# Routing of a mixture of experts: keys in twelve rows, slot one-hots on another engine, gates in a list of their own

**Profile.** The page is one execution under the profiler, slowest core; times in us unless marked ns, Lnnn a source line. Parts: engine busy times, 40 slices in busy tenths (PEclk is TensorE's granted clock), DMA queues, the critical chain, the costliest instruction groups (busy, mean ns, idle before and its releaser), DMA issues.

```text
span 268.2 us, 5876 instructions
## 1 busy us (share of the span) xinstructions
PE 247.6 (92%) x2097; PEld 186.8 (70%) x2098; DVE 177.9 (66%) x358; ACT 124.5 (46%) x187; POOL 70.6 (26%) x81
## 2 busy tenths in 40 slices
PE   5989989999999999866989999999999999999980
PEld 2677977989888898532469888888666666666550
DVE  6598989998989989778929989883323333323130
ACT  2236839869686794370015666652232332232310
POOL 7074307043070200010330322324223313320111
PEclk9999997999999999957599999999999999999997
DMA  6999578698998936976249883011010011110000
GB/s 140 264 229 311 152 257 287 197 376 204 325 282 261 314 69 216 329 224 237 49 112 357 325 242 127 33 56 34 30 39 29 10 34 33 33 26 24 7 26 21
DMA packets 14481, 42.37 MB, mean 158 GB/s; under 512 B 3827, under 2 KB 5933, under 8 KB 14458
## 3 DMA queue, kind: packets, MB, share of 16 engines
q1 hardware_dynamic: 12458, 37.54, 45.7%
q0 software_dynamic: 1824, 4.35, 5.3%
q10 hardware_dynamic: 176, 0.17, 0.3%
HBM read 38.50 MB, written 4.99 MB: 162 GB/s over the span
## 4 chain that ended last, share of the span: by engine, by line
PE 74%; DVE 8%; DMA 7%; issue 4%; SPq 3%; ACT 2%; POOL 0%; DVEq 0%; POOLq 0%; ACTq 0%
PE psU L1003 20%; PE psS L982 10%; PE psS L825 6%; PE psS L968 5%; PE psO L968 5%; DMA W<-in_qk 5%; PE psO L847 5%; PE psO L990 3%; PE psU L836 3%; PE psS L758 3%; PE psM L803 3%; PE psA L753 2%; DMA stage<-in_w 2%; PE psM L950 2%; PE psA L816 1%
## 5 line engine op out<-in xcount | busy, mean ns | idle before, releaser
L1003 PE MATMUL psU<-W,hidT 128*128 128x320 f16 (+1 forms) x384 | 54.8, 299 | 0.4 <-DVE hidT L1463 0.4
L1003 PEld LDWEIGHTS psU<-W,hidT 128*128 128x128 f16 x384 | 37.5, 98 | 14.7 <-issue 0.9
L536 POOL DMA_INDIRECT out<-rows,outid x16 | 16.2, 1010 | 73.7 <-DVE rows L1470 73.7
L982 PE MATMUL psS<-W,xT 128*128 x128 | 28.9, 379 | 0.0
L847 PEld LDWEIGHTS psO<-W,hidT 128*128 128x128 f32 x192 | 25.2, 192 | 2.1
L1447 DVE TENSOR_TENSOR xT<-psM,xT 128x384 f16<-128x384 f32 x15 | 8.4, 557 | 26.1 <-ACT xT L689 26.1
L491 POOL TENSOR_TENSOR W<-W 128x640 f32<-128x640 f32 x6 | 11.0, 1834 | 55.4 <-DMA W<-in_kvo 26.1
L825 PE MATMUL psS<-W 104*128 104x256 f32 x96 | 25.4, 400 | 0.0
L847 PE MATMUL psO<-W,hidT 128*128 128x41 f32 x192 | 23.5, 272 | 0.0
L982 PEld LDWEIGHTS psS<-W,xT 128*128 128x128 f16 x128 | 12.5, 98 | 13.6 <-issue 0.3
L825 PEld LDWEIGHTS psS<-W 104*128 104x128 f32 x96 | 18.4, 200 | 2.3
(11 more groups left out here) (196 smaller groups left out, 474.9 us busy)
## 6 DMA issues: line engine op xcount, KB each, us to landing
stage<-in_w SPq DMA_DIRECT2D x9, 640.0 KB, 5.0
stage<-in_w SPq DMA_DIRECT2D x11, 512.0 KB, 5.5
W<-in_kvo SPq DMA_DIRECT2D x5, 968.0 KB, 6.9
W<-in_w SPq DMA_DIRECT2D x8, 512.0 KB, 4.5
W<-in_w SPq DMA_DIRECT2D x6, 640.0 KB, 5.6
rows<-in_w SPq DMA_DIRECT2D x5, 512.0 KB, 4.5
W<-in_qk SPq DMA_DIRECT2D x6, 416.0 KB
x_rows<-rows SPq DMA_DIRECT2D x12, 192.0 KB, 6.5
```

The costliest lines, as they stand in the source:

```text
L536: pool.indirect_dma_start(out[:, :], bass.IndirectOffsetOnAxis(ap=outid[:], axis=0), ybuf, None, bounds_check=TOK - 1, oob_is_err=False).t ...
L982: last = mm(psS[:, half], x[:, k * P:(k + 1) * P], w, start=(n == 0), stop=(n == len(terms(t)) - 1))
L1003: last = mm(psU[:, 0:DM], h[:, k * P:(k + 1) * P], w, start=(k == 0 and n == 0), stop=(k == FC - 1 and n == 2))
```

**Starting point.**

| what | us |
|---|---|
| PE busy, DVE busy, ACT busy, POOL busy | 247.6, 177.9, 124.5, 70.6 |
| last x ready (DVE L1288 starts, takes) | 108.96, 0.82 |
| first transposes of the last x (PE L792) | 110.11 |
| second last logits kept before the transposes (DVE L1162) | 109.70 |
| last logits kept (DVE L1162) | 113.07, 0.17 |
| key ready (DVE L1365) | 115.06, 0.17 |
| six transposes of the keys (PE L922) | 115.29, 1.44 |
| six transposes of the codes (PE L927) | 119.61, 0.80 |
| codes in one-hots by expert (DVE L1385) | 121.01, 0.21 |
| gate value of each token (DVE L1387 to L1389) | 121.26 to 122.13 |
| warm-up gather lands, GpSimd's memset (POOL L505) | 122.12, 0.41 |
| placement products (PE L940) end | 129.86 |
| first row gather (POOL L526) | 131.12, 1.01 |
| transposes of the first tile (PE L950) | 136.24 |
| first up projection (PE L968) | 138.11 |

**Computes.**

```python
for t in range(S):                     # attention, per batch and head
    m_new = maximum(f[t] + m, i[t])
    C = exp(f[t] + m - m_new) * C + exp(i[t] - m_new) * outer(v[t], k[t])
    n = exp(f[t] + m - m_new) * n + exp(i[t] - m_new) * k[t]
    y[t] = sigmoid(o[t]) * (C @ q[t]) / maximum(abs(n @ q[t]), 1)
...
for s in range(S):                     # routing, per batch
    fresh_e = argmax(logits[b, s])
    e = fresh_e if s == 0 or local_gate[b, s] < 0.5 else prev_e
    prev_e = e
    p = softmax(logits[b, s])
    out[b, s] = p[e] * (relu(x[b, s] @ w1[e]) @ w2[e])
```

**Patch.** The keys are turned into twelve rows of 128 instead of two of 768; each row is scanned by itself, and the last code of every row is carried to the next rows by a small product and a scan over twelve values. The last x is made in two halves, one for each batch. GpSimd makes the one-hots of the slots, as soon as these are known. The gate values are written to a contiguous list in DRAM and gathered for each tile by GpSimd, three tiles at a time, with an index list that a second set of placement products makes. Filler counts and the place of the early weight splits on VectorE change, and rows of x lose their column 384.

```diff
...
-GAP = dict(x=5, lift=1, key=4, scan=5, code=1, place=10, gather=20, split=2, last=5)
+GAP = dict(x=1, lift=1, key=6, scan=4, code=4, place=18, gather=18, split=3, last=5)
...
+            pool.memset(ptile[:], 0.0).then_inc(s_zero, 1)
+            pool.wait_ge(s_zero, 4)
+            pool.wait_ge(s_rv, R_SLOT)
+            for n in range(NT):
+                pool.tensor_scalar(hot[:, n], iotab, rt["slot"][:, n:n + 1], None, ALU.is_equal).then_inc(s_hot, 1)
...
+            def gates_of(group):
+
+                for t in range(3 * group, min(3 * group + 3, TILES)):
+                    pool.indirect_dma_start(ptile[:, t:t + 1], None, gs[:, :],
+                                            bass.IndirectOffsetOnAxis(ap=gsrc[:, t:t + 1], axis=0),
+                                            bounds_check=TOK - 1, oob_is_err=False).then_inc(s_gate[group], 16)
+
+            gather(0)
+            pool.wait_ge(s_gate_perm, 1)
+            for t in range(1, 3):
                 gather(t)
+            pool.wait_ge(s_rv, R_GSRC)
+            pool.wait_ge(s_pw, 16)
+            gates_of(0)
             for t in range(E - 1):
                 gather(t + 3)
                 write(t)
+                if t + 1 < GROUPS:
+                    gates_of(t + 1)
             n3 = tile_count(pool)
             with pool.Fori(E - 1, TILES - 3) as t:
                 with pool.If(t < n3):
...
+                if x_of == NC - 1:
+                    pe.wait_ge(s_xb, b + 1)
...
-            psK = psA[0:2].rearrange("p a n -> p (a n)")
-            for c in range(NC):
-                last = nc.tensor.transpose(psK[:, c * P:(c + 1) * P], rt["key"][:, 2 * c:2 * c + 2], const("ident"))
-            last.then_inc(s_kt, 1)
+            nc.tensor.transpose(psA[0:NT, 0, 0:P], rt["key"], const("ident")).then_inc(s_kt, 1)
+
             idle(psS[:, 1], GAP["scan"])
             pe.wait_ge(s_rv, R_CODE)
-            for c in range(NC):
-                last = nc.tensor.transpose(psM[:, 2 * c:2 * c + 2], coder[:, c * P:(c + 1) * P],
-                                           const("ident")[0:2, 0:2])
-            last.then_inc(s_ct2, 1)
+            nc.tensor.transpose(psM[:, 0:NT], coder, const("ident")[0:NT, 0:NT])
+            mm(psM[:, 16:16 + NT], onesr, lastd, start=True, stop=True).then_inc(s_ct2, 1)
 
             idle(psS[:, 1], GAP["code"])
             pe.wait_ge(s_rv, R_OHB)
             mm(psO[:, 0, 0:E * NT], trib, ohb, start=True, stop=True)
...
+            def placed(out, ids):
+
+                for n in range(NT):
+                    pe.wait_ge(s_hot, n + 1)
+                    last = mm(out, hot[:, n], ids[:, n], start=(n == 0), stop=(n == NT - 1))
+                return last
...
+            pe.wait_ge(s_rv, R_NAMED)
+            placed(psU[:, 0:TILES], named).then_inc(s_inv_perm, 1)
+            pe.wait_ge(s_rv, R_GATE)
+            placed(psA[:, 1, 0:TILES], eqn).then_inc(s_gate_perm, 1)
...
+            def last_x():
+
+                dve.wait_ge(s_th, NC)
+                dve.wait_ge(s_tx, 2 * (NC - 1))
+                dve.wait_ge(s_xr, 4 * (NC - 1))
+                for b in range(B):
+                    at = slice(H * b, H * (b + 1))
+                    hn = obuf[:, at, 0:D]
+                    vv.tensor_tensor(hn, hn, rd[:, at, None].to_broadcast([P, H, D]), ALU.mult).then_inc(s_hn, 1)
+                    dve.wait_ge(s_hn, NC + b)
+                    vv.scalar_tensor_tensor(out=xw[:, b].rearrange("p (h d) -> p h d", d=D),
+                                            in0=th.rearrange("p (h d) -> p h d", h=BH)[:, at], scalar=1.0, in1=hn,
+                                            op0=ALU.add, op1=ALU.mult).then_inc(s_xb, 1)
+                dve.wait_ge(s_xb, B)
+                dve.sem_inc(s_x, 1)
...
+            dve.wait_ge(s_first, 1)
...
+            route(vv.tensor_tensor(ne("eq"), lg[:, :, 0:E], over_e("mx"), ALU.is_ge))
+            route(vv.tensor_tensor(ne("eq"), ne("eq"), dect, ALU.mult))
+            route(vv.tensor_reduce(rt["val"], ne("eq"), AX.X, ALU.max))
+
+            route(vv.scalar_tensor_tensor(out=rt["key"], in0=lg[:, :, E:E + 1].rearrange("p n a -> p (n a)"),
+                                          scalar=HALF_SIG, in1=rt["val"], op0=ALU.is_lt, op1=ALU.mult))
+            assert r[0] == R_KEY
             route(vv.tensor_tensor(ne("sub"), lg[:, :, 0:E], over_e("mx"), ALU.subtract))
...
+            route(vv.memset(rt["ones"], 1.0))
+            route(vv.memset(onesr, 1.0))
+            route(vv.memset(rt["ce"][:, 0:1], 0.0))
+
+            dve.wait_ge(s_kt, 1)
+            route(vv.tensor_scalar(keyz, psA[0:NT, 0, 0:P], 0.0, None, ALU.is_equal))
+            route(vv.tensor_tensor_scan(coder, keyz, psA[0:NT, 0, 0:P], 0.0, ALU.mult, ALU.add))
+            route(vv.tensor_scalar(batches(lastd), by_batch(const("ident")[0:NT, 0:NT]), coder[:, P - 1:P], None,
+                                   ALU.mult))
+            assert r[0] == R_CODE, r[0]
             dve.wait_ge(s_ra, 1)
             route(vv.tensor_reduce(rt["sum"], ne("exl"), AX.X, ALU.add))
             route(vv.tensor_scalar(rt["sum"], rt["sum"], 1e-9, None, ALU.add))
+
+            dve.wait_ge(s_ct2, 1)
+            lasts = psM[:, 16:16 + NT]
+            route(vv.tensor_scalar(rt["lz"], lasts, 0.0, None, ALU.is_equal))
+            route(vv.tensor_tensor_scan(rt["ce"][:, 1:NT + 1], rt["lz"], lasts, 0.0, ALU.mult, ALU.add))
+            route(vv.scalar_tensor_tensor(out=by_batch(rt["fill"]), in0=by_batch(psM[:, 0:NT]), scalar=0.0,
+                                          in1=batches(rt["ce"][:, 0:NT]), op0=ALU.is_equal, op1=ALU.mult))
+            route(vv.tensor_tensor(rt["code"], psM[:, 0:NT], rt["fill"], ALU.add))
+            route(vv.tensor_tensor(ohb.rearrange("p (e n) -> p e n", e=E), const("dec").rearrange("p (e n) -> p e n", e=E),
+                                   rt["code"][:, None, :].to_broadcast([P, E, NT]), ALU.is_equal))
+            assert r[0] == R_OHB, r[0]
             route(vv.reciprocal(rt["rs"], rt["sum"]))
...
-            dve.wait_ge(s_kt, 1)
-            psK = psA[0:2].rearrange("p a n -> p (a n)")[:, 0:S]
-            route(vv.tensor_scalar(keyz, psK, 0.0, None, ALU.is_equal))
-            route(vv.tensor_tensor_scan(coder, keyz, psK, 0.0, ALU.mult, ALU.add))
-            assert r[0] == R_CODE, r[0]
-            route(vv.memset(rt["ones"], 1.0))
-            dve.wait_ge(s_ct2, 1)
-            route(vv.tensor_copy(rt["code"], psM[:, 0:NT]))
-            route(vv.tensor_tensor(en("oh"), const("dec").rearrange("p (e n) -> p e n", e=E),
-                                   rt["code"][:, None, :].to_broadcast([P, E, NT]), ALU.is_equal))
-            route(vv.tensor_copy(ohb, rt["oh"]))
-            assert r[0] == R_OHB, r[0]
-            route(vv.tensor_tensor(by_tile("pe"), ne("exl"), by_tile("oh"), ALU.mult))
-            route(vv.tensor_reduce(rt["pp"], by_tile("pe"), AX.X, ALU.add))
-            route(vv.tensor_tensor(rt["psel"], rt["pp"], rt["rs"], ALU.mult))
-            assert r[0] == R_PSEL, r[0]
 
             dve.wait_ge(s_rk, 1)
-            route(vv.tensor_copy(rt["tot"], psO[:, 1, 0:E * NT]))
-            route(vv.tensor_tensor_scan(rt["incl"], const("reset"), rt["tot"], 0.0, ALU.mult, ALU.add))
+            route(vv.tensor_tensor_scan(rt["incl"], const("reset"), psO[:, 1, 0:E * NT], 0.0, ALU.mult, ALU.add))
             route(vv.tensor_tensor(rt["b1"], psO[:, 0, 0:E * NT], rt["incl"], ALU.add))
-            route(vv.tensor_tensor(rt["b1"], rt["b1"], rt["oh"], ALU.mult))
+            route(vv.tensor_tensor(rt["b1"], rt["b1"], ohb, ALU.mult))
             with nc.allow_low_precision(reason="one term of each sum is not zero, and it is a whole number"):
-                route(vv.tensor_reduce(ranki, by_tile("b1"), AX.X, ALU.add))
+                route(vv.tensor_reduce(ranki, by_tile(rt["b1"]), AX.X, ALU.add))
...
-                vv.tensor_scalar(hot[:, n], iotab, rt["slot"][:, n:n + 1], None, ALU.is_equal).then_inc(s_rv, 1)
-            assert r[0] == R_HOT, r[0]
+            route(vv.tensor_tensor(named, eqn, const("idm")[:, :, None].to_broadcast([P, NT, TILES]), ALU.mult))
+            assert r[0] == R_NAMED, r[0]
...
+            dve.wait_ge(s_gate_perm, 1)
+            route(vv.tensor_scalar(gsrc[:], psA[:, 1, 0:TILES], float(NOID), None, ALU.add))
+            assert r[0] == R_GSRC, r[0]
+            route(vv.tensor_tensor(by_tile(rt["pe"]), ne("exl"), by_tile(ohb), ALU.mult))
+            route(vv.tensor_reduce(rt["pp"], by_tile(rt["pe"]), AX.X, ALU.add))
+            route(vv.tensor_tensor(psel, rt["pp"], rt["rs"], ALU.mult))
             assert r[0] == ROUTE_STEPS, r[0]
 
-            for n in range(EARLY_LOWS - 2):
+            for n in range(EARLY_LOWS - 4):
                 late_low(n)
 
...
```

More of the change, by code:

```diff
@@ L38 @@
 DUP = 320
-PCOL = 384
-ROW = 385
+ROW = 384
 NOID = 2048
@@ L63 @@
 G_L0, G_B0, G_L1, G_A1, G_B1, G_L, G_A, G_B, G_EG = 5, 12, 16, 18, 19, 23, 25, 26, 27
```

(127 more changed lines are left out.)

2 lines of the change are left out of this document (1 added, 1 removed).

**After the run.** Slower: a run takes 3.5% more time than it did.

The changed kernel took 281.57 us (median of 10 runs, 277.94 to 284.09) against 271.24 us for the kernel before on the same chip (268.79 to 275.58). The ratio is 1.035, with a 95% interval of 1.0294 to 1.0406: 3.5% slower. The chip has a faster and a slower state, and every ratio here is of executions in the faster one, so it can differ from the quotient of the medians, which are over all executions. The profiled execution took 277.72 us, with a span of 275.8 us, 7.6 us more than before. It was the quickest of the changed kernel's executions, so some 2 us of the 3.5% stand in no trace.

The account below looks back on a forecast made before the run. It took VectorE's chain of small steps in the route, from last logits to first tile transposes, to set the time; 3.5 + 1.4 - 0.5 = 4.4 us saved, plus a little from dropped copies, gave 266.0 us, range 263.5 to 269.0 us.

Parts of the forecast that it names:

- Gate gathers, taken as 0.5 us: Tile steps: three gate gathers at about 1.05 us each bring the next row gather close to its need; 0.5 us lost.
- The rival that the small packets themselves clog the DMA engines: From the rows-first run's own expectation: gate-gather packets slow row gathers, waits stay, ratio near 1.035; no chance given.
- One-hots on GpSimd, taken as 0.3 us each: Placement: one-hots leave VectorE; GpSimd makes twelve of 128 columns at 0.3 us each by about 126.3 us.
- the engine would be free only after 122.5 us: Before the one-hots: GpSimd is free only after 122.5 us, when the warm-up gather and its memset are over.
- Names 4 us earlier, at 123.5 us: VectorE's route chain: shorter scans, fewer transposes and an earlier key make the placement ready about 4 us earlier, near 123.5 us.
- the halves of the last x: Before the last logits: halves save nothing, as both transposes still wait for logits that VectorE keeps after x.
- 1.4 us from a filler that no longer outlasts the gather: Behind the placement: twenty fillers at clock 0.50 outlasted the gather; 1.4 us come back if denser filler keeps the clock up.
- opposite case: One-hots 0.6 us each, eighteen fillers at half clock, gate gathers holding six steps 0.7 us each: 272 us; slower 0.05.

Follow-up runs that it names:

- the last variant: Changed kernel with one-hots on VectorE, row gathers first, last x whole with five fillers ahead, four before the keys: 269.62 us against 270.52 us, ratio 0.9991.

**Why the prediction was wrong.**

The forecast was 266.0 us (263.5 to 269.0 us), 4.4 us and a little more below the 270.66 us known then; measured was 281.57 us against 271.24 us, 3.5% slower. The main cause is GpSimd's queue. The kernel puts two new kinds of work on it, and both delay what others wait for. With the row gathers moved ahead of the gate gathers, all gate gathers kept, the kernel took 273.98 us, and its ratio to the kernel before fell from 1.035 (1.0294 to 1.0406) to 1.0151 (1.0037 to 1.0266). With the one-hots put back on VectorE in addition it took 270.36 us, a ratio of 1.0016 (0.9969 to 1.0062). So the order of the gathers is the largest part, the one-hots the second.

**Gate gathers, taken as 0.5 us: this term failed most.** The forecast had their price right (about 1 us and 0.3 us between two) and saw that the next row gather lands close to its need, and then charged only half a microsecond. In the trace the row gather of tile 4 was issued at 158.52 us in place of 152.89 us. It took 6.04 us to land, where the median of the row gathers is 3.1 us; weight loads had been issued at 157.37 us, and no run tells what they added to it. TensorE waited 3.6 us there and 0.7 us for a later tile, and the stretch from the first scatter to the last grew from 111.1 to 116.2 us. With the rows first it was 111.7 us, and these waits were gone, though one row gather took 6.6 us to land there too. The rival that the small packets themselves clog the DMA engines fell with this run, since it issued every one of them. That tiny gathers aren't cheap stands in the Trainium skill, "DMA: Bandwidth & Descriptors", section "Anatomy of one DMA — SWDGE (gpsimd) path", which gives a DMA from GpSimd a fixed cost of about 2 us whatever its size. The trace agrees: a gather of four bytes a token landed 2.4 us after its issue in the median, a scatter of whole rows 2.5 us. That is the time to landing; what held up the row gather was the time in GpSimd's queue.

**One-hots on GpSimd, taken as 0.3 us each: mis-sized by two.** They took 0.60 us each, 7.21 us in all, against 2.04 us on VectorE. The estimate scaled down casts of 256 columns from other lines; an operation with a comparison against a column of values was in no row. They ended 4.6 us behind the list of names, which the placement also needs, and the placement ended 4.85 us behind the names, where it ends 2.3 us behind them with one-hots on VectorE. That the engine would be free only after 122.5 us was right (123.63 us). The Trainium skill, "GPSIMD Engine Reference", section "8. Key points", calls VectorE about twice as fast for elementwise work; here it was 3.5 times (0.17 us against 0.60 us), and the measurement decides.

**Names 4 us earlier, at 123.5 us: they came at 126.35 us, 1.2 us earlier than before.** The arithmetic of the steps was not far off: from the last logits to the names 3.1 us were saved, even though the six fillers behind the logits, at half clock, ended 1.0 us after the key was ready. But the last logits came 1.9 us later. The forecast took the halves of the last x for neutral. In fact each half costs its own instructions (0.49 us four times in place of 0.82 us twice), TensorE waits longer, and the granted clock fell to half before the last logits: 1.54 us each in place of 0.93 us. With x whole they took 0.93 us again; with the halves kept and five fillers put back they took 1.39 and 1.54 us. With both edits to GpSimd's work, x whole and four fillers before the keys the one-hots started 3.4 us earlier than in the kernel before, so the step's size was about right once this was away. That is read from traces; in time the variants with x whole and in halves can't be told apart.

**1.4 us from a filler that no longer outlasts the gather: 0.5 us of it came.** TensorE idled between the one-hots, the clock was at 0.50 from 130 to 134 us, and eighteen fillers took 6.07 us. Placement to transposes was 6.1 us, 0.5 us less than before. Five variants had the one-hots on VectorE and the placement in one piece. In the one with only the row gathers moved in addition the clock stayed at 1.00 there, eighteen fillers took 4.04 us, and the transposes began 4.8 us behind the placement's end. In the other four the clock fell at the placement or behind it all the same, the fillers took 5.19 to 5.73 us, and the transposes began 5.5 to 6.0 us behind its end. So the gain is real where the clock holds, but a placement without holes doesn't secure that, and what does stays open.

**What the sum didn't have at all: the end of the program.** GpSimd's closing DRAIN took 2.77 us before and 4.33 us after; it stands on the path, as the span ends behind it. It was 4.32 to 4.33 us in every variant, and all kept the gate gathers. In the variant with both edits, x whole and four fillers before the keys the first tile was 4.0 us earlier than before and the last scatter 3.3 us, but the end 1.8 us; in the timed runs its ratio was 0.9991 (0.9962 to 1.002), no difference that can be measured. So even this repaired version gives back more than half of its shorter route in the trace, and all of it in the times.

The forecast's own opposite case had named the parts: one-hots at 0.6 us each, eighteen fillers at half clock, gate gathers that hold up tile steps. The first two came true as they stand, and the third in two waits of 3.6 and 0.7 us, where six of 0.7 us were named. It was given 272 us and, slower as a whole, a chance of 0.05. Its own numbers add up to more: no gain at the placement, two fillers fewer at half clock (0.7 us), six times 0.7 us, together about 274 us.

Open: no variant was run with the shorter scans and with the gates left in their column, so that the DRAIN's share in time, as against in the trace, was not isolated. The one-hot edit alone was not told apart in time from the changed kernel (1.0266, 1.014 to 1.0392), and the intervals with the rows first and with both edits still overlap, though the medians are 3.6 us apart. Why the traced gain of 1.8 us is no more than 0.9 us between the medians of the last variant and the kernel before wasn't settled either; each trace is one execution, and the kernel before had executions from 268.77 us up beside this variant.

**What to carry to other kernels.**

Before work is moved to an idle engine, ask what stands behind it in that engine's queue: in the kernel before GpSimd waited 73.7 us for its scatters' data, and this was no reserve, because row gathers that TensorE needs were queued behind the additions. Issue what others wait for first, and count a tiny indirect transfer at its full price, here 1.4 us of queue time (1.13 us on average and 0.3 us to the next). A filler or a chain step is sized at one clock; when a change opens a hole ahead of it, look at the granted clock of the stretch before adding the saved steps up.

**What the runs showed of the hardware.**

GpSimd's closing DRAIN was longer with more indirect transfers: 2.77 us after 33 of them (16 row gathers, 16 scatters, one warm-up), 4.32 to 4.33 us after 52 (19 gate gathers more). That is 0.084 and 0.083 us for each; two counts don't prove a law, and no run varied the count alone. The clock fell to half behind TensorE's wait for the last x where x came in halves: in the variant with halves and five fillers, fillers ended at 107.61 us, the transposes began at 109.32 us, and the clock of 108 to 110 us was 0.89 and then 0.50. With x whole the fillers ended at 108.92 us, the transposes began at 110.14 us, and the clock stayed at 1.00 there.
